# A two-layer gated kernel: who makes the high and low halves of the weights, and when

## What was changed

ACT no longer scales a staged chunk in place: it writes the scaled chunk as FP16 straight into the high half. DVE then makes the low half from the unscaled chunk in one operation, chunk * scale - high, and POOL does none of the splitting. For weights 1 to 3 the high half of a chunk waits for the low half of the chunk before it. The scale of weights 2 and 3 comes from sums of absolute values on ACT, taken in the output phases of tiles 5 and 6, and no longer from maxima on DVE; all such sums write their elementwise result to an unused FP16 buffer. The halves of weights 2 and 3 are all made in the output phases of tiles 6 and 7. Tile 0's pooling of q and k stands at the end of the start phase on DVE, before the first dve_x_max.

```diff
@@ -517,19 +517,17 @@
         def act_weight_sum(act, i, c):
 
             act.wait_ge(w_in[i][c], 16)
-            act.activation(g_words[:, CW * (c % 4):CW * (c % 4 + 1)], stage(i, c), ACT.Abs,
+            if c + i > 1:
+                act.wait_ge(w_chunk_max, WCH * i + c)
+            act.activation(unused[:, :], stage(i, c), ACT.Abs,
                            accum_out=w_max[:, i, c:c + 1]).then_inc(w_chunk_max, 1)
 
-        def act_weight_scaled(act, i, c):
+        def act_weight_hi(act, i, c):
             act.wait_ge(w_scale_steps, 3 * i + 3)
-            act.activation(stage(i, c), stage(i, c), ACT.Copy,
-                           scale=w_scl[:, i, WSCALE:WSCALE + 1]).then_inc(w_scaled, 1)
-
-        def dve_weight_hi(dve, i, c):
-            dve.wait_ge(w_scaled, WCH * i + c + 1)
             if i:
-                dve.wait_ge(w_lo, WCH * i + c)
-            dve.tensor_copy(half(i, 0, c), stage(i, c)).then_inc(w_hi, 1)
+                act.wait_ge(w_lo, WCH * i + c)
+            act.activation(half(i, 0, c), stage(i, c), ACT.Copy,
+                           scale=w_scl[:, i, WSCALE:WSCALE + 1]).then_inc(w_hi, 1)
 
...
 
-        def pool_weight_lo(pool, i, c):
-            pool.wait_ge(w_hi, WCH * i + c + 1)
-            pool.tensor_tensor(half(i, 1, c), stage(i, c), half(i, 0, c), ALU.subtract).then_inc(w_lo, 1)
+        def dve_weight_lo(dve, i, c):
+            dve.wait_ge(w_hi, WCH * i + c + 1)
+            dve.scalar_tensor_tensor(out=half(i, 1, c), in0=stage(i, c), scalar=w_scl[:, i, WSCALE:WSCALE + 1],
+                                     in1=half(i, 0, c), op0=ALU.mult, op1=ALU.subtract).then_inc(w_lo, 1)
 
 
         ROW_AT, SCALE_AT = 1, 3
-        SCALED_AT = {1: [3 + c for c in range(WCH)]}
-        SCALED_AT[2] = SCALED_AT[3] = [5, 8, 11, 14, 16, 17, 18, 19]
-        HI_AT = {1: [4 + 2 * c for c in range(WCH)]}
-        HI_AT[2] = HI_AT[3] = [9 + 2 * c for c in range(WCH)]
-        LO_AT = [5 + 2 * c for c in range(WCH)]
-        MAX_AT = {2: [17, 19, 21, 23, 25, 28, 29, 30], 3: [16, 18, 20, 22, 24, 25, 26, 27]}
+        SUM_AT = {2: [17, 19, 21, 23, 25, 27, 28, 29], 3: [17 + 2 * c for c in range(WCH)]}
+        HI_AT = {1: [5, 8, 11, 15, 17, 19, 21, 23], 2: [16 + 2 * c for c in range(WCH)], 3: [16 + c for c in range(WCH)]}
+        LO_AT = {1: [6, 9, 12, 16, 18, 20, 22, 24], 2: [16, 17, 20, 21, 24, 25, 28, 29], 3: [16, 17, 20, 21, 22, 24, 25, 26]}
 
         def dve_weight_at(dve, i, place):
             if i is None:
@@ -564,12 +560,14 @@
                 dve_weight_row(dve, i)
             if place == SCALE_AT:
                 dve_weight_scale(dve, i)
-            if place in HI_AT[i]:
-                dve_weight_hi(dve, i, HI_AT[i].index(place))
-
-        def act_weight_at(act, i, place):
-            if i is not None and place in SCALED_AT[i]:
-                act_weight_scaled(act, i, SCALED_AT[i].index(place))
+            if place in LO_AT[i]:
+                dve_weight_lo(dve, i, LO_AT[i].index(place))
+
+        def act_weight_at(act, i, next_i, place):
+            if i is not None and place in HI_AT[i]:
+                act_weight_hi(act, i, HI_AT[i].index(place))
+            if next_i is not None and place in SUM_AT[next_i]:
+                act_weight_sum(act, next_i, SUM_AT[next_i].index(place))
 
 
         def x_col(row):
@@ -758,9 +756,8 @@
 
         MAX_SLOTS = [2, 3, 4, 5, 6, 7, 8, 9]
         SCALE_SLOT = 10
-        SCALED_SLOTS = [10, 11, 12, 13, 14, 15, 16, 17]
-        HI_SLOTS = [11, 12, 13, 14, 15, 16, 17, 18]
-        LO_SLOTS = [12, 14, 16, 18, 20, 22]
+        HI_SLOTS = [10, 11, 12, 13, 14, 15, 16, 17]
+        LO_SLOTS = [11, 12, 13, 14, 15, 16, 17, 18]
         SUM_SLOTS = [15, 16, 17, 18, 19, 20, 21, 22]
 
         PLACE0 = 1
@@ -893,15 +890,16 @@
                     dve_weight_top(dve, 0)
                     dve_weight_row(dve, 0)
                     dve_weight_scale(dve, 0)
-                if k in HI_SLOTS:
-                    dve_weight_hi(dve, 0, HI_SLOTS.index(k))
+                if k in LO_SLOTS:
+                    dve_weight_lo(dve, 0, LO_SLOTS.index(k))
+            dve_pool(dve, 4, 0, False)
             dve.wait_ge(o_used, START)
             dve_x_max(dve, 0, 0, 0)
             dve_split(dve, 0, 0, 0)
             dve_weight_top(dve, 1)
 
             def tile(t, attention, weight=None, next_weight=None, last=False):
-                if attention:
+                if attention and weight is None:
                     dve_pool(dve, 2 * t + 4, 0, False)
                 for f in range(FC):
                     dve_gate1(dve, t, f)
@@ -916,8 +914,6 @@
                         for k, half_slot in slots_in(attention, place):
                             slot_dve(dve, 2 * t + 4, k, SEG, half_slot)
                         dve_weight_at(dve, weight, place)
-                        if next_weight is not None and place in MAX_AT[next_weight]:
-                            dve_weight_max(dve, next_weight, MAX_AT[next_weight].index(place))
                     splits = d == (0 if last else 2)
                     if splits and attention:
                         dve.wait_ge(o_used, STEPS * (2 * t + 6))
@@ -961,29 +957,30 @@
         def _(act):
             for k in range(START + V_LAG):
                 slot_act(act, 0, k, START, first=True)
-                if k in SCALED_SLOTS:
-                    act_weight_scaled(act, 0, SCALED_SLOTS.index(k))
+                if k in HI_SLOTS:
+                    act_weight_hi(act, 0, HI_SLOTS.index(k))
                 if k in SUM_SLOTS:
                     act_weight_sum(act, 1, SUM_SLOTS.index(k))
 
-            def tile(t, attention, weight=None):
+            def tile(t, attention, weight=None, next_weight=None):
                 for f in range(FC):
                     act_hidden1(act, t, t, f)
                     if f:
                         act_high(act, 0, t, f - 1)
                     for k, half in slots_in(attention, f):
                         slot_act(act, 2 * t + 4, k, SEG, half)
-                    act_weight_at(act, weight, f)
+                    act_weight_at(act, weight, next_weight, f)
                 act_high(act, 0, t, FC - 1)
                 for place in range(FC, 2 * FC):
                     for k, half in slots_in(attention, place):
                         slot_act(act, 2 * t + 4, k, SEG, half)
-                    act_weight_at(act, weight, place)
+                    act_weight_at(act, weight, next_weight, place)
 
             tile(0, True, 1)
-            with act.Fori(1, ATT_TILES) as t:
+            with act.Fori(1, ATT_TILES - 1) as t:
                 tile(t, True)
-            tile(ATT_TILES, False, 2)
+            tile(ATT_TILES - 1, True, None, 2)
+            tile(ATT_TILES, False, 2, 3)
             tile(NT1 - 1, False, 3)
 
             def tile2(t, first):
@@ -1025,26 +1022,15 @@
                                channel_multiplier=0).then_inc(mask_set, 1)
             for k in range(START + V_LAG):
                 slot_pool(pool, 0, k, START, first=True)
-                if k in LO_SLOTS:
-                    pool_weight_lo(pool, 0, LO_SLOTS.index(k))
-
-            def segment(t, weight=None):
+
+            def segment(t):
                 for place in range(2 * FC):
-
-                    if weight is not None and place < 2 * (WCH - len(LO_SLOTS)) and place % 2 == 0:
-                        pool_weight_lo(pool, 0, len(LO_SLOTS) + place // 2)
-                    if weight is not None and place in LO_AT:
-                        pool_weight_lo(pool, weight, LO_AT.index(place))
                     for k, half in slots_in(True, place):
                         slot_pool(pool, 2 * t + 4, k, SEG, half)
 
-            segment(0, 1)
+            segment(0)
             with pool.Fori(1, ATT_TILES) as t:
                 segment(t)
-            for c in range(WCH):
-                pool_weight_lo(pool, 2, c)
-            for c in range(WCH):
-                pool_weight_lo(pool, 3, c)
 
 
 # ---- launch: one core; the host only lays the inputs out ----
```

More of the change, by code:

```diff
@@ L145, in gated_kernel @@
         w_top = sb("w_top", [P, 4])
+        unused = sb("unused", [P, CW], F16)
         used[0] = 0
@@ L195, in gated_kernel @@
         w_scale_steps = sem("w_scale_steps")
-        w_scaled = sem("w_scaled")
         w_hi = sem("w_hi")
```

## The program it belongs to

```python
out_local = softmax_band(scale * q @ k.T) @ v          # |i - j| < 4
out_up = repeat(softmax(scale * q4 @ k4.T) @ v4, 4)    # q4, k4, v4: means of 4 rows
x = (out_up + out_local)                               # 2304 x 512
h = x @ moe_w_in;  x = (h * (1 / (1 + exp(-h)))) @ moe_w_out
h = x @ moe2_w_in; out = where(h > 0, h, exp(min(h, 0)) - 1) @ moe2_w_out
```

## The kernel as it stood

| | before |
|---|---|
| median of 3 runs | 965.77 us (965.43 to 967.0) |
| the profiled execution's own time | 963.48 us |
| its span in the profile | 961.6 us |
| PE busy | 907.1 us (94%) |
| DVE busy | 562.1 us (58%) |
| ACT busy | 417.0 us (43%) |
| POOL busy | 170.4 us (18%) |
| chain of waits, by engine | PE 82%, DVE 10%, ACT 3%, issue 2%, POOL 2%, DMA 1% |

### One profiled run, no edit

One profiled execution on the slowest core, in us unless ns is written; L12 is line 12 of the kernel. 1 busy time (PEld: TensorE's weight loads), 2 busy tenths in 40 slices (PEclk: granted clock), 3 DMA queues, 4 the chain that ended last, 5 costly groups with the idle time before them and its releaser, 6 DMA issues.

```text
span 961.6 us, 18743 instructions
## 1 busy us (share of the span) xinstructions
PE 907.1 (94%) x6759; PEld 599.5 (62%) x6759; DVE 562.1 (58%) x1255; ACT 417.0 (43%) x1203; POOL 170.4 (18%) x172
## 2 busy tenths in 40 slices
PE   4876789999999999999998979999999999999998
PEld 2554567777777777777776656546455455554553
DVE  4895795847647467476686754617347154373450
ACT  2684761743617436164260614416236063271440
POOL 3356452221212202121042240000000000000000
PEclk8877999999999999999999989999999999999999
DMA  8544201110111101100400000000000000000000
GB/s 262 188 154 151 110 15 51 39 51 13 50 50 37 50 13 50 50 0 0 175 2 1 1 1 1 2 33 1 12 22 0 22 11 11 22 0 22 12 1 33
DMA packets 16269, 41.32 MB, mean 43 GB/s; under 512 B 1792, under 2 KB 1792, under 8 KB 16224
## 3 DMA queue, kind: packets, MB, share of 16 engines
q1 hardware_dynamic: 16224, 40.72, 12.6%
HBM read 36.00 MB, written 4.72 MB: 42 GB/s over the span
## 4 chain that ended last, share of the span: by engine, by line
PE 82%; DVE 10%; ACT 3%; issue 2%; POOL 2%; DMA 1%; SPq 0%; DVEq 0%; ACTq 0%
PE psum L638 35%; PE psum L739 19%; PE psum L691 17%; DVE g_words L675 3%; PE psum L298 2%; PE psum L256 2%; PE psum L274 2%; DMA slots<-in_v_rows 1%; POOL slots L549 1%; PE psum L440 1%; DVE w_max L493 1%; PE psum L244 1%; PE psum L292 1%; DVE slots L532 1%; DVE gs L665 1%
## 5 line engine op out<-in xcount | busy, mean ns | idle before, releaser
L638 PE MATMUL psum<-xs_words,slots 128*128 128x288 f16 (+1 forms) x2688 | 394.7, 305 | 11.8 <-DVE gs L665 7.1
L638 PEld LDWEIGHTS psum<-xs_words,slots 128*128 128x128 f16 x2688 | 259.1, 98 | 130.3 <-DVE gs L665 7.7
L691 PE MATMUL psum<-g_words,slots 128*128 128x288 f16 x1536 | 204.5, 289 | 0.0
L739 PE MATMUL psum<-slots,g_words 128*128 128x512 f16 x864 | 188.1, 379 | 0.0
L691 PEld LDWEIGHTS psum<-g_words,slots 128*128 128x128 f16 x1536 | 148.4, 99 | 40.2
L739 PEld LDWEIGHTS psum<-slots,g_words 128*128 128x128 f16 x864 | 84.6, 98 | 100.1
L378 POOL TENSOR_TENSOR slots<-slots,stat 96x408 f32<-96x408 f32 (+1 forms) x80 | 64.3, 804 | 292.6 <-DVE stat L371 292.6
L648 ACT ACTIVATE act<-psum,x_scl 128x288 f32<-128x288 f32 x64 | 32.0, 500 | 154.7 <-PE psum L638 154.7
L711 ACT ACTIVATE slots<-psum,x_scl 128x384 f32<-128x384 f32 x96 | 55.8, 581 | 87.6 <-PE psum L638 87.6
L675 DVE SCALAR_TENSOR_TENSOR g_words<-gs,g_words 128x288 f16<-128x288 f32 x128 | 86.9, 679 | 0.0
L549 POOL TENSOR_TENSOR slots<-slots 128x1024 f16<-128x1024 f32 x32 | 68.4, 2139 | 95.2 <-DVE slots L532 95.2
(11 more groups left out here) (74 smaller groups left out, 821.8 us busy)
## 6 DMA issues: line engine op xcount, KB each, us to landing
slots<-in_w_in SPq DMA_DIRECT2D x16, 512.0 KB, 9.4
slots<-in_w_out SPq DMA_DIRECT2D x16, 512.0 KB, 7.8
slots<-in_v_win SPq DMA_DIRECT2D x16, 306.0 KB
slots<-in_k_t SPq DMA_DIRECT2D x16, 291.0 KB, 3.1
slots<-in_q_t SPq DMA_DIRECT2D x16, 288.0 KB, 2.8
slots<-in_v_rows SPq DMA_DIRECT2D x32, 144.0 KB
out<-slots SPq DMA_DIRECT2D x18, 256.0 KB, 2.0
```

The source lines that it names most:

```text
L638: mm = pe.matmul(dst, w[:, a, f // FG, c, P * (f % FG):P * (f % FG) + P], xs[:, b, c, :], start=(c == 0 and (a, b) == (0, 0)), stop=(c == ...
L691: mm = pe.matmul(dst, w_out1_parts[:, a, d, f // (FC // 2), f % (FC // 2), :], g1[:, b, f, :], start=(f == 0 and (a, b) == (0, 0)), stop=( ...
L739: mm = pe.matmul(dst, g2[:, b, f, P * o:P * o + P], w_out2_parts[:, a, f // FG, f % FG, :], start=(f == 0 and (a, b) == (0, 0)), stop=(f = ...
```

## On the chip

Run time went down by 2.5%.

The change takes 941.62 us (median of 4 runs, 940.58 to 944.34) against 965.83 us before: a ratio of 0.9752, 95% interval 0.9728 to 0.9775, 24 us faster. The profiled execution took 942.47 us, with a span of 940.6 us, 21.0 us less than before's.

A forecast was written before the change was run, and what follows sets the result against it. The prediction took PE to bound the kernel except where weights are split. Gains of 13.5 us in tiles 6 and 7, 6 us in tile 0 and 5 us in the start phase gave 24.5 us, or 941.3 us; range 932 to 953.

The forecast's parts named there:

- PE bounds the kernel except where weights are split: Whole kernel: tiles between 166 and 458 us keep PE always busy; tile 0 takes 75 us, tiles 6 and 7 idle PE.
- Tiles 6 and 7, predicted 13.5 us: Tiles 6 and 7: of 14.7 us PE idle and some 4 us slow clock, about 5 us stays; gain 13.5 us.
- The slow clock behind such a wait: Tiles 6 and 7: granted clock of 0.97 and 0.94 costs some 4 us, counted within the 13.5 us term.
- Subtractions on GpSimd stretch DVE's operations: Beside a 2.13 us POOL subtraction a small DVE operation takes 2.24 us, not 0.45; removing 32 subtractions ends this stretching.
- The hidden phases freed of splitting: Tiles 6 and 7: their hidden phases become free of weight splitting; no separate size given.
- Tile 0, predicted 6 us: Tile 0: 16.6 us over a normal tile; 1.13 us high halves still interrupt ACT's gates, so 6 us gained.
- The start phase, predicted 5 us: Start phase, DVE and ACT nearly full: 5 us from lost stretching, net of 1.5 us for pooling before the x maximum.
- The rival: Eight serial high, low, sum steps (29 us) overrun 23.6 us output phases, tile 0 gains nothing: near 970 us; slower 0.04.

## Review

### Why the prediction was right

The main cause of the 24 us is that DVE, whose operations in order stand between PE and its next input, was relieved where its queue had no slack. PE waits in each output phase for the x maximum, the largest activation of the next tile, which DVE takes behind all that is queued ahead of it. Two parts of the change were run alone on the kernel before: taking the weight maxima of two weights off DVE (sums on ACT) gave 8.6 us, moving the subtractions from GpSimd to DVE gave 6.1 us, and both together 15.4 us. The remaining 8.5 us came with the high half written straight by ACT, which removes a 0.69 us copy per chunk from DVE, together with the new places and the earlier pooling; these were not run apart, except that beginning the halves of the last two weights in the hidden phase (the first 16 places of a tile) left the time as it was (940.5 us).

Before, DVE's timeline ahead of the x maximum of tile 6 shows a copy that waited for GpSimd, then maxima:

```profile
510.63 0.69 DVE L532 CAST slots<-slots 128x1024 f16<-128x1024 f32 x1 [1.19 <-POOL slots L549]
...
511.67 4.59 DVE L493 TENSOR_REDUCE w_max<-slots 128x1 f32<-128x1024 f32 x4
516.17 1.34 DVE L587 TENSOR_REDUCE x_scl<-x_all 128x1 f32<-128x1152 f32 x1
```

and PE's timeline in tile 7, where no maxima stand in the way:

```profile
563.36 0.59 PE L545 MATMUL psum<-x_scl,ones 128*128 128x1 f32 x2 [5.47 <-DVE x_scl L587]
563.80 20.09 PE L691 MATMUL psum<-g_words,slots 128*128 128x288 f16 x144
```

Point by point:

- PE bounds the kernel except where weights are split, and the gain has to lie there: right. The five attention tiles and layer 2 kept their lengths to 0.1 us; tile 0 lost 6.7 us, tile 6 8.8 and tile 7 5.3.
- Tiles 6 and 7, predicted 13.5 us: 14.1 measured. In tile 6 the 4.27 us wait for the x maximum stood behind copies and maxima on DVE, as the prediction read it; with the sums alone it vanished and the tile shrank by 6.9 us. With the maxima put back on DVE in the changed kernel the wait returned with 4.09 us and the time rose to 945.9 us.
- The slow clock behind such a wait, predicted as part of that term: right, and visible in both directions. The 48 matmuls behind the wait in tile 6 took 7.35 us before, 6.04 us after, and 7.42 us with the maxima back. How much it costs is partly luck: with the low halves moved alone the same wait of 4.43 us was followed by 8.86 us.
- Subtractions on GpSimd stretch DVE's operations, so that removing them pays: the stretching is real, but it is not what paid in tiles 6 and 7. With the subtractions moved to DVE alone, the gate operations took 0.53 us on average instead of 0.68, and tile 6's hidden phase stayed at 27.6 us (27.5 before), because the low halves took the place of the stretching. What GpSimd cost was DVE's waiting for it in the output phases: in tile 7, 4.4 us ahead of the x maximum. With the move alone PE's wait there fell from 5.47 to 3.20 us, and the 144 matmuls behind it from 20.09 to 17.80 us; that is the 4.7 us that tile 7 gained of its 5.3. In tile 6 the same move lost 1.7 us, 1.5 of them clock, as the queue still held the maxima. In tile 0 it gave 4.5 of the 6.7 us, and what part of that was stretching was not taken apart.
- The hidden phases freed of splitting, named as a benefit: this step was wrong in its reason. The phase of tile 6 did shrink, from 27.5 to 24.2 us. Of these 3.3 us, 0.9 went with the maxima alone (26.6 us), which had held up the head of the tile. With the halves begun early in the changed kernel it took 25.3 us, so the place is worth 1.1 us there; but the output phase was then 0.6 us shorter, tile 7's head wait of 0.89 us was gone, and the kernel's time was the same.
- Tile 0, predicted 6 us: 6.7 measured. The prediction counted 16.6 us over a normal tile, from 58.4 us a tile. That divides a window of 292 us by five, but the five tiles take 304.1 us, 60.8 each, so the excess was 14.0 us. The 6 us was a choice below either, and the misreading did no harm.
- The start phase, predicted 5 us from the lost stretching, net of 1.5 us for the pooling: the mis-sized term. The two traces give 0.2 us. Since the rest of the kernel hardly varies, the runs' totals give the start's scatter: 851.8 us of the changed kernel's span lie behind it, and the medians of the runs leave about 3.4 us of gain in the start and the scatter of tile 0 (24.2 less 20.8 us in the tiles). Part of the missing gain is chance: DVE had weight 0's maxima done at 42.7 us before and at 44.4 us after, ahead of anything that the change touches, and from there to tile 0's first matmul the traces took 46.3 and 44.4 us. One stretched operation on PE's path was found: DVE's first split of tile 0's activations, beside a subtraction, took 2.51 us and now takes 0.36, and PE's wait for it fell from 3.08 to 0.93 us. The pooling, 1.5 us now ahead of the x maximum, takes most of that back. In the attention part little was to be had: DVE's eight copies there took 14.5 us before, three of them stretched to over 3 us, and the eight low halves that replace them take 12.2 us.

DVE's timeline in the start phase, before:

```profile
50.09 3.21 DVE L532 CAST slots<-slots 128x1024 f16<-128x1024 f32 x1
...
57.07 3.32 DVE L532 CAST slots<-slots 128x1024 f16<-128x1024 f32 x1
...
85.84 2.51 DVE L612 TENSOR_SCALAR xs_words<-x_all,x_scl 128x288 f16<-128x288 f32 x1
```

and after, where the split of activations takes 0.36 us:

```profile
52.85 1.65 DVE L547 SCALAR_TENSOR_TENSOR slots<-slots,w_scl 128x1024 f16<-128x1024 f32 x1
...
55.94 1.97 DVE L547 SCALAR_TENSOR_TENSOR slots<-slots,w_scl 128x1024 f16<-128x1024 f32 x1
```

- The prediction took the lost stretching of the start phase without setting the longer low halves against it. A kernel that left out 7.9 us of this DVE work gained only some 2.5 us, not clear of the intervals; what paces the start phase, DVE or TensorE at its lower clock between its small matmuls, stays open.
- The rival, that high, low and sum steps in series overrun the output phases, did not come about: ACT's sum of one chunk runs beside DVE's low half of another, six low halves were done before the x maximum was due in tile 6, and PE waited 0.35 us. Only a little of it is seen, 0.89 us at the head of tile 7, where the last sum ended late.

The total, 941.3 us by the sum and 941.6 us measured, came out closer than its terms deserve: the tiles gave 1.3 us more than was forecast and the start less. In tile 7 the wait of 2.26 us that is left was followed by 144 matmuls in 19.47 us; with the halves begun early a wait of 2.33 us was followed by 17.80 us. So 1.7 us of the total hang on the clock alone.

### What to carry over

Add up, for one phase of the bounding engine, everything that a helper engine has queued in order ahead of the value that the bounding engine needs next, its waits for a third engine included. What exceeds the phase is paid, whichever instruction the profile names as the releaser. Work moved off the helper pays only until the queue fits: 9.7 us of maxima in front of one short reduction were worth 6.9 us in tile 6, clock included. Count a preparation step by engine and queue before arguing about its place: here the place of the halves was worth nothing in time. And read a move stage by stage: the subtractions taken from GpSimd gained 4.7 us in tile 7, where DVE waited for them, and nothing, or a loss, in tile 6.

### What the runs showed of the hardware

A GpSimd operation blocked some DVE operations until its end and others not at all. In tile 6 before the change a subtraction ran from 486.84 us for 2.13 us, and a DVE operation with two SBUF inputs begun at 487.04 us ended at 489.28 us, 0.31 us after it: it took 2.24 us instead of 0.45. DVE maxima with one SBUF input kept 1.21 us beside the same subtractions. This is what the Trainium skill states in SBUF — State Buffer, section "Who interferes with whom": a DVE instruction with two SBUF inputs contends with a GpSimd instruction that reads SBUF, and the lock is exclusive. The trace agrees. The new low half has two SBUF inputs too, and in the start phase, where GpSimd still normalises attention rows, it took as much as 1.97 us instead of 1.28. Two inputs are not the only case: copies of one SBUF input from FP32 to FP16 took up to 3.32 us instead of 0.69, and the split of activations, also of one, took 2.51 us instead of 0.36, each with a subtraction running beside it.

On the same 128x1024 chunks the subtraction took 2.13 us on GpSimd and 1.22 us on DVE, and the form that also scales took 1.28 us on DVE: the scaling cost next to nothing there.

The granted clock behind a wait of PE did not follow from the wait's length alone. Behind waits of 4.09 to 4.43 us in tile 6, 48 matmuls took 7.35, 7.42 and 8.86 us in three kernels, at granted clocks of 0.79, 0.78 and 0.67, where 6.04 us at 1.00 is undisturbed. Behind a wait of 3.20 us in tile 7, 144 matmuls took 17.80 us in one trace and 19.39 us in another; behind waits of 2.26 and 2.33 us they took 19.47 and 17.80 us.
